# Gated linear attention with experts and a dense layer: the magnitude's sum of squares moved from VectorE to TensorE, and VectorE's scaled queries moved to the piece's head

**Profiler page.** One profiled execution on the slowest core, in us unless ns is written; L12 is line 12 of the kernel. 1 busy time (PEld: TensorE's weight loads), 2 busy tenths in 40 slices (PEclk: granted clock), 3 DMA queues, 4 the chain that ended last, 5 costly groups with the idle time before them and its releaser, 6 DMA issues. The chain is left out here.

```text
span 1090.7 us, 15015 instructions
## 1 busy us (share of the span) xinstructions
PE 862.2 (79%) x5628; PEld 761.8 (70%) x5628; DVE 602.1 (55%) x1009; ACT 508.3 (47%) x875; POOL 70.3 (6%) x94
## 2 busy tenths in 40 slices
PE   0223333369999999592999994999999999999998
PEld 0123332359999999531989994788888888888887
DVE  4999999984554554127767673443333333333332
ACT  5788888874444423123555552333233232233222
POOL 1000000000000000000233331000000000000000
PEclk9966666669999999795999997899999999999999
DMA  4234443326676111481966622001001010000000
GB/s 108 87 130 130 130 130 131 108 87 134 143 141 129 44 45 44 128 300 51 344 216 211 216 96 84 30 1 47 12 1 59 1 58 1 1 29 1 30 0 29
DMA packets 79911, 100.06 MB, mean 92 GB/s; under 512 B 32322, under 2 KB 68442, under 8 KB 79584
## 3 DMA queue, kind: packets, MB, share of 16 engines
q1 hardware_dynamic: 72800, 83.58, 25.2%
q0 software_dynamic: 3712, 10.81, 3.5%
q10 hardware_dynamic: 3328, 4.72, 1.5%
HBM read 77.62 MB, written 22.35 MB: 92 GB/s over the span
## 5 line engine op out<-in xcount | busy, mean ns | idle before, releaser
L1498 PE MATMUL banks<-dense_xT,w_even 128*128 128x512 f32 x864 | 215.0, 394 | 1.4 <-DVE dense_xT L1397 1.4
L1511 PE MATMUL banks<-dense_hT,w_out_split 128*128 128x512 f32 x864 | 211.6, 389 | 0.0
L560 PE MATMUL banks<-attention 128*96 128x128 f32 x384 | 77.9, 392 | 167.6 <-ACT attention L308 129.5
L1420 DVE TENSOR_TENSOR leaky<-low,banks 128x512 f32<-128x512 f32 x96 | 66.0, 688 | 256.5 <-ACT low L1460 256.5
L560 PEld LDWEIGHTS banks<-attention 128*96 128x96 f32 x384 | 69.6, 188 | 175.7 <-issue 101.8
L1498 PEld LDWEIGHTS banks<-dense_xT,w_even 128*128 128x128 f32 x864 | 162.3, 189 | 35.3 <-DVE dense_xT L1397 1.8
L1511 PEld LDWEIGHTS banks<-dense_hT,w_out_split 128*128 128x128 f32 x864 | 162.0, 188 | 34.6 <-DVE dense_hT L1423 0.8
L1460 ACT ACTIVATE low<-banks 128x512 f32<-128x512 f32 x96 | 57.5, 599 | 271.8 <-PE banks L1498 271.8
L605 PE MATMUL banks<-attention 96*96 96x96 f32 x512 | 85.9, 249 | 0.0
L607 PE MATMUL banks<-attention 96*96 96x96 f32 x512 | 85.2, 248 | 0.0
L1423 DVE TENSOR_TENSOR dense_hT<-leaky,dense_hT 128x512 fp32r<-128x512 f32 x96 | 65.7, 684 | 0.1
(11 more groups left out here) (182 smaller groups left out, 1389.1 us busy)
## 6 DMA issues: line engine op xcount, KB each, us to landing
w_raw_even<-in_moe_w SPq DMA_DIRECT2D x8, 1536.0 KB, 6.9
w_raw_odd<-in_moe_w SPq DMA_DIRECT2D x8, 1536.0 KB, 9.2
attention<-in_a_re SPq DMA_DIRECT2D x16, 288.0 KB, 3.0
attention<-in_a_im SPq DMA_DIRECT2D x16, 288.0 KB, 3.6
attention<-in_v POOLq DMA_DIRECT2D x16, 288.0 KB, 6.8
attention<-in_k SPq DMA_DIRECT2D x16, 288.0 KB, 4.7
attention<-in_q SPq DMA_DIRECT2D x16, 288.0 KB, 5.2
q_back<-attention SPq DMA_DIRECT2D x16, 288.0 KB, 3.9
```

Of the source, the lines that this page charges most:

```text
L560: ins = nc.tensor.transpose(psT[n % 4][:D2, i * P:(i + 1) * P], tile[:, (j % NB) * TPB + i].rearrange("p c d -> p (c d)"), ident)
L1420: nc.vector.tensor_tensor(act_h[:, g % 3], low[:, g % 3], psH[g % 3], ALU.max).then_inc(s_act, 1)
L1498: ins = nc.tensor.matmul(psH[g % 3], W_in[:, a, k, f * P:(f + 1) * P], xT[:, n % 2, b, k], start=(k == 0 and (a, b) == SPLIT[0]), stop=(k ...
L1511: ins = nc.tensor.matmul(psO[m], W_out[:, a, f, m * P:(m + 1) * P], hT[:, g % HR, b], start=(f == 0 and (a, b) == SPLIT[0]), stop=(f == KF ...
```

**Starting point.**

| what | value |
|---|---|
| median of 3 runs | 1094.09 us (1090.18 to 1094.42) |
| the profiled execution's own time | 1092.32 us |
| its span in the profile | 1090.7 us |
| one steady piece, 139.44 to 153.39 us: VectorE busy | 13.85 us of 13.95 |
| the same: ScalarE busy | 12.37 us |
| the same: TensorE busy with matmuls | 5.03 us, granted clock 0.62 |

**Computes.**

```python
def _attn_ref(q, k, v, a_re, a_im):            # (4, 8, 768, 48) each
    mag = np.sqrt(a_re * a_re + a_im * a_im)
    scale = np.minimum(mag, 0.999) / (mag + 1e-06)
    a_re_n, a_im_n = (a_re * scale, a_im * scale)
    for t in range(S):
        # S_re, S_im: complex state, times a_n, plus k v^T
        new_re = ar * S_re - ai * S_im
        new_im = ar * S_im + ai * S_re
        S_re, S_im = (new_re + kv, new_im)
        y[:, :, t] = np.einsum('bhd,bhde->bhe', q[:, :, t], S_re)
```

**Modification.** The sum of the squares of a, `max(sqr, 1e-30) + sqi`, is done by VectorE only for the first two pieces. From the third piece on TensorE does it: four matmuls with the identity, two accumulated into each of the banks 6 and 7, 288 columns each. The logarithm (ScalarE) and the first multiplication of the normalisation (VectorE) then read the sum in PSUM, and the floor of 1e-30 becomes a bias of the logarithm. On TensorE's queue the sum of piece s + 4 stands behind the transposes of piece s. In the slots beside the step chain, the place of the sum (slot 0) goes to the first instruction of the scaled q and k, the multiplication with q (L416 of before), which stood in slot 2; slot 2 is then empty.

```diff
-    sqr, sqi, m2, r0, r2, e, u, n2, w0, z = (temps[:, i * W:(i + 1) * W] for i in range(10))
+    sqr, sqi, first_m2, r0, r2, e, u, n2, w0, z = (temps[:, i * W:(i + 1) * W] for i in range(10))
+
+    HW = W // 2
+    FIRST = 2
+    first_m2 = first_m2.rearrange("p (b w) -> p b w", b=2)
+    summed_m2 = banks[:, 6:8, 0:HW]
...
-    MAG2_SLOT, NORM_SLOT, SCALE_SLOTS, NORMALISE_SLOTS = 0, 1, (2, 3, 4, 5, 6), (7, 8, 8, 9)
+    NORM_SLOT, SCALE_SLOTS, NORMALISE_SLOTS = 1, (0, 3, 4, 5, 6), (7, 8, 8, 9)
...
+            nc.gpsimd.memset(floor, 1e-30)
...
-                nc.scalar.activation(e, m2, ACT.Ln).then_inc(s_act, 1)
+                nc.scalar.activation(e.rearrange("p (b w) -> p b w", b=2), first_m2 if s < FIRST else summed_m2, ACT.Ln, bias=floor).then_inc(s_act, 1)
...
-                nc.vector.scalar_tensor_tensor(m2, sqr, 1e-30, sqi, ALU.max, ALU.add).then_inc(s_m2, 1)
+                nc.vector.scalar_tensor_tensor(first_m2.rearrange("p b w -> p (b w)"), sqr, 1e-30, sqi, ALU.max, ALU.add).then_inc(s_m2, 1)
...
-                    nc.vector.tensor_tensor(u, m2, r2, ALU.mult).then_inc(s_dve, 1)
+                    halves = (t.rearrange("p (b w) -> p b w", b=2) for t in (u, r2))
+                    nc.vector.tensor_tensor(next(halves), first_m2 if s < FIRST else summed_m2, next(halves), ALU.mult).then_inc(s_dve, 1)
...
-                if slot == MAG2_SLOT and s + 1 < NP:
+                if slot == 0 and s + 1 < FIRST:
                     mag2(s + 1)
...
+            def mag2(s):
+                pe.wait_ge(s_asq, s + 1)
+                pe.wait_ge(s_scale, s + START)
+                for half in range(2):
+                    for c in range(2):
+                        ins = nc.tensor.matmul(summed_m2[:, half], ident, squared[:, c, half * HW:(half + 1) * HW], start=c == 0, stop=c == 1)
+                ins.then_inc(s_m2, 1)
+
+            for s in range(FIRST, 4):
+                mag2(s)
             for s in range(NP):
                 for j in range(2 * NB):
...
                     ins.then_inc(s_tr, 1)
+                if s + 4 < NP:
+                    mag2(s + 4)
```

More of the change, by code:

```diff
@@ L39, with attention @@
 CAP = 0.4995
-def attention(nc, q, k, v, a_re, a_im, x_dram, q_back, k_back, decayed, mem, parts, psum, sem):
+def attention(nc, q, k, v, a_re, a_im, x_dram, q_back, k_back, decayed, mem, parts, banks, psum, sem):
     B, H, S, D = q.shape
@@ L101, in attention @@
     epsilon = mem("epsilon", 1)
+    floor = mem("floor", 1)
     ones = mem("ones_column", 1)
@@ L1572, in program @@
             parts.append(scope.enter_context(nc.sbuf_tensor("swap_rounded", [2 * D, 2 * D], F32R))[:, :])
-            attention(nc, q, k, v, a_re, a_im, x_dram, q_back, k_back, decayed, take, parts, psum, sem)
+            attention(nc, q, k, v, a_re, a_im, x_dram, q_back, k_back, decayed, take, parts, wide_psum, psum, sem)
             taken[0] = 0
```

**Effect.** The kernel needs nearly the same time, 0.44% more.

| | before | after |
|---|---|---|
| median | 1091.56 us (7 runs, 1090.18 to 1094.42) | 1096.56 us (7 runs, 1095.47 to 1098.91) |
| ratio of the two | | 1.0044, 95% interval 1.0032 to 1.0056 |
| span of the profiled execution | 1090.7 us | 1094.8 us |
| VectorE busy over the span | 602.1 us | 594.9 us |
| steady pieces, head to head | 13.95 us | 14.47 and 14.36 us in turn |

The change makes the program 0.44% slower, 5.0 us by the medians, although VectorE's busy time is 7.2 us less. The touched stage ends 6.0 us later.

What follows compares the result with a forecast made beforehand. VectorE looked like the only limit, with ScalarE's chain close behind (0.17 us slack). Twelve pieces at 0.55 us and three at 0.15 gave +7, less perhaps 1: 1100.3 us, range 1095.5 to 1104.

Steps and rivals of the forecast that it cites:

- the norm would come 0.6 later and the head 0.5 late: Steady piece: scaled queries (1.35 us) at the head start norm and ScalarE's chain 0.6 us later, next head 0.5 late.
- the wait for the norm's reciprocal: Second scaled q and k instruction (L420): VectorE ready at 3.55 us, reciprocal ends at 4.2, start about 0.15 later; saving gone.
- Twelve pieces: Third to fourteenth pieces, in which ScalarE has all of its work: 0.55 us lost each, 6.6 us.
- three others: Three pieces besides the third to fourteenth: 0.15 us lost each.
- The bias of the logarithm: First logarithm on ScalarE now has a bias tensor: about 0.08 us more, from 0.76 against 0.67 for the chain's biased one.
- The hand-over from ScalarE to the head: From the end of the minus-imaginary part (L286) to the next head: about 0.05 us, taken off the 0.17 slack.
- a more active TensorE would serve the copies sooner: ScalarE's copies of TensorE's results: served sooner, perhaps 1 us taken off the sum of +7.

**Why the prediction was right in the main, and which of its steps were off.**

**The main cause.** The program became slower because the instruction at the piece's head became longer, not because of the move to TensorE. With only the two places exchanged, and the sum left on VectorE, the kernel took 1097.69 us against 1091.48 before; with only the sum moved to TensorE, and the scaled queries left where they stood, it took 1086.79. The change as a whole took 1096.56 against 1091.56. With the scaled queries at the head, the sum may stand on either engine: 1097.69 and 1096.56 us lie within each other's spread.

**How a place costs time.** The norm of the cumulative product releases ScalarE: reciprocal, roots (seven instructions, not six), squares, eight copies and the minus-imaginary part (L286) follow with almost no gap, and the next head waits for the last of them. Before, that round ended 0.17 us ahead of the head: L286 started at 152.53, took 0.69, and the head came at 153.39. The scaled queries take 1.35 us where the sum took 0.75, and both stand ahead of the norm. The norm went from 1.41 to 2.02 us behind the head, ScalarE's last instruction ended after VectorE's, and the head waited 0.41 us for it. The forecast said that the norm would come 0.6 later and the head 0.5 late. That step held: the norm came 0.61 later, and the head 0.52 and 0.41 late in turn.

**Where VectorE's saving went.** The forecast said that the wait for the norm's reciprocal would use it up. It did. Here are the lines of before, then those of the changed kernel; L428 is L420 of before, the instruction of the scaled q and k that needs the reciprocal:

```profile
139.44 0.56 DVE L463 TENSOR_TENSOR attention<-attention 128x384 f32<-128x384 f32 x1
139.92 0.75 DVE L383 SCALAR_TENSOR_TENSOR attention<-attention 128x576 f32<-128x576 f32 x1
140.58 0.35 DVE L468 TENSOR_TENSOR attention<-attention 128x192 f32<-128x192 f32 x1
```

```profile
145.41 0.55 DVE L471 TENSOR_TENSOR attention<-attention 128x384 f32<-128x384 f32 x1
145.99 0.36 DVE L476 TENSOR_TENSOR attention<-attention 128x192 f32<-128x192 f32 x1
146.95 0.76 DVE L428 TENSOR_TENSOR attention<-attention 128x576 f32<-128x576 f32 x1 [0.60 <-ACT attention L305]
```

The sum held VectorE for 0.66 us (139.92 to 140.58). After, L428 waited 0.60 for the reciprocal. In the emptied slot the second step instruction follows the first directly, 0.58 us behind its start; where another instruction stands between them, that one follows after 0.47, so the empty slot costs 0.11. And L428 no longer overlaps the instruction ahead of it, 0.09. Together 0.80 spent against 0.66 saved: L428 came 0.14 later than before, at 4.23 instead of 4.09 us behind the head, against a forecast of 0.15.

**The sum of the forecast.** Twelve pieces were to lose 0.55 us each and three others 0.15 each, about 7 us, of which up to 1 was to come back. The twelve lost 0.52 and 0.41 in turn, 5.5 us together: 0.14 each on VectorE's way through the piece, with its wait for the reciprocal, and 0.38 or 0.27 in waiting at the head, where twelve waits add up to 4.3 us. Of the three others two lost 0.13 and 0.14 and the last, at the stage's end, 0.35. The touched stage ended 6.0 us later, against 6.2 of the forecast. When the minus-imaginary part was issued ahead of the last two copies, the waits at the head went and the 0.14 stayed, and the program came down to 1093.12.

**Two terms were mis-sized.**
- The bias of the logarithm was put at 0.08 us and cost 0.055: 0.667 before, 0.722 after. The same line shows why. Its columns are count, duration in ns (least, median, most), first and last start, and form; first the pieces that read the sum from PSUM, then the two that read it from SBUF:

```profile
L278 ACT ACTIVATE attention<-banks,attention x14: 722/722/723, 31.9 to 219.0; 128x576 f32<-128x576 f32 x14
L278 ACT ACTIVATE attention<-attention x2: 774/774/775, 6.8 to 17.9; 128x576 f32<-128x576 f32 x2
```

  The bias tensor and the two-part view added 0.107, and reading from PSUM took 0.052 back. The Trainium skill, in "ScalarE: Activation LUTs", section "What ACT_TABLE_LOAD costs", puts a pointer operand at about 93 ns for each instruction; the unchanged biased logarithm (760 ns against 667 without) agrees. The Trainium skill, in "VectorE: DVE Perf Modes", section "The TRN2 errata — SBUF-src ops pay a fixed extra latency per instruction", has ScalarE's fixed cost 52 cycles of 1.2 GHz lower for a source in PSUM, which is 43 ns; the 52 ns here agree roughly.
- The hand-over from ScalarE to the head was put at 0.05 us and measured 0.10 (L293 ended at 157.09, the head started at 157.19).

**One term had the wrong cause.** Up to 1 us was taken off because a more active TensorE would serve the copies sooner. About that much came, but not from TensorE. From the first copy to the start of the minus-imaginary part a piece took 4.00 or 4.01 us before. In the changed kernel it took 3.96 and 3.84 in turn, some 1.3 us less over twelve pieces. With only the two places exchanged it took 3.95 and 3.83 in turn, with no added matmul and a granted clock of 0.62 between 139 and 195 us (before 0.63, in the changed kernel 0.74). The single copies took as long as before, too (535 and 561 ns on average before, 537 and 559 after). What differs is that before the minus-imaginary part waited for VectorE as well, for the normalised a that it negates (L399). The end of two neighbouring pieces before:

```profile
151.14 1.35 DVE L399 TENSOR_TENSOR attention<-attention 128x1152 f32<-128x1152 f32 x1
151.41 1.20 ACT L313 COPY attention<-banks 96x384 f32<-96x384 f32 x2 [0.16 <-PE banks L560]
152.53 0.69 ACT L286 ACTIVATE attention<-attention 128x576 f32<-128x576 f32 x1
...
165.10 1.35 DVE L399 TENSOR_TENSOR attention<-attention 128x1152 f32<-128x1152 f32 x1
165.24 1.20 ACT L313 COPY attention<-banks 96x384 f32<-96x384 f32 x2
166.49 0.68 ACT L286 ACTIVATE attention<-attention 128x576 f32<-128x576 f32 x1
```

And in the changed kernel (L407 is L399, L293 is L286):

```profile
154.57 1.35 DVE L407 TENSOR_TENSOR attention<-attention 128x1152 f32<-128x1152 f32 x1
155.34 1.19 ACT L320 COPY attention<-banks 96x384 f32<-96x384 f32 x2 [0.16 <-PE banks L578]
156.42 0.67 ACT L293 ACTIVATE attention<-attention 128x576 f32<-128x576 f32 x1
...
169.04 1.35 DVE L407 TENSOR_TENSOR attention<-attention 128x1152 f32<-128x1152 f32 x1
169.70 1.20 ACT L320 COPY attention<-banks 96x384 f32<-96x384 f32 x2
170.78 0.67 ACT L293 ACTIVATE attention<-attention 128x576 f32<-128x576 f32 x1
171.55 0.56 DVE L471 TENSOR_TENSOR attention<-attention 128x384 f32<-128x384 f32 x1 [0.30 <-ACT attention L293]
```

Before, L286 started 0.04 us behind the end of L399 in both pieces, so ScalarE had a little more to spare than the 0.17 us show. After, L293 started 0.50 and 0.39 behind the end of L407 and followed its last copy. In every second piece a copy waits 0.16 us for TensorE; before, that wait was hidden behind L399, and now it is what tells the pieces of 14.47 us from those of 14.36.

**The time.** The forecast was 1100.3 us, 6.2 above a median of three runs of before, 1094.09. With more runs that median is 1091.56 and the difference 5.0 us, 0.44% (0.32% to 0.56%). The range held the time. The forecast gave its highest chance, 0.65, to a program more than 0.5% slower; the median lies just short of that, 5.0 us against a bound of 5.5, and the bound is inside the interval. The touched stage does not account for the missing 1 us, as it ended 6.0 us later against 6.2 forecast. The forecast put what comes behind the stage at nothing, and the profiled executions differ there.

**What stays open.** From the first rotation of the state to the first dense matmul the code is the same in all kernels, and it took 426.4 us before and 423.8 after. It took 425.0 with only the sum moved, 428.2 with only the places exchanged and 422.6 with the minus-imaginary part earlier. These are single executions, and so are the times at which the stage ended; so it isn't shown that the changed kernel won 2.6 us back there.

**What to carry to other kernels.**

An engine that is busy 99% of a loop is not its only limit: compare the end of the other engine's round with the moment at which the next round wants it. Here 0.17 us of slack stood against an instruction 0.6 us longer, placed ahead of the one that releases the other engine. Issuing the instruction that the head waits for ahead of ScalarE's last two copies won 3.4 us of the 5.0 back; filling the emptied slot with other useful work was not tried. After taking work off a nearly full engine, leave the other places alone first and measure: 4.7 us were won by the same offload without the rearrangement.

**What the runs showed of the hardware.**

- In the preparing stage TensorE's granted clock rose with the added matmuls, from 0.63 to 0.74 (a mix of its levels of 1.2 and 2.4 GHz), while its matmul busy time went from 19.79 to 26.90 us of 56. With only the sum moved it was 0.76 in that stretch, with only the places exchanged 0.62. ScalarE's copies of TensorE's results took as long as before.
- VectorE's multiplication took 747 ns with one operand in PSUM and 758 with both in SBUF (128x576 f32), so the reader that was moved to PSUM did not pay for it. In the changed kernel, with the columns as above:

```profile
L396 DVE TENSOR_TENSOR attention<-banks,attention x14: 745/747/749, 36.8 to 223.8; 128x576 f32<-128x576 f32 x14
L396 DVE TENSOR_TENSOR attention<-attention x2: 757/758/759, 11.6 to 22.7; 128x576 f32<-128x576 f32 x2
```
